# Attention, routing and two feed-forward layers on one core: new transitions at the first and last pair, output rows copied by two engines, the last group in halves

**Trace summary.** One profiled execution on the slowest core, in us unless ns is written; L12 is line 12 of the kernel. 1 busy time (PEld: TensorE's weight loads), 2 busy tenths in 40 slices (PEclk: granted clock), 3 DMA queues, 4 the chain that ended last, 5 costly groups with the idle time before them and its releaser, 6 DMA issues.

```text
span 958.4 us, 22353 instructions
## 1 busy us (share of the span) xinstructions
PE 855.8 (89%) x7748; PEld 789.6 (82%) x7748; DVE 780.2 (81%) x2081; ACT 496.4 (52%) x1092; POOL 167.2 (17%) x186
## 2 busy tenths in 40 slices
PE   5999999932599999999999999999999999999894
PEld 3777777721589989998998899899989988999894
DVE  4777777746589988989898899889898988996683
ACT  3667666600237723862573377238525732772662
POOL 2233334441002020102102010201021020103001
PEclk9999999965699999999999999999999999999998
DMA  5665667669123032003301220320033012203000
GB/s 107 174 152 151 153 185 208 179 225 304 47 83 95 1 112 88 23 0 111 111 0 45 94 83 0 111 88 23 1 110 111 0 57 95 70 0 103 9 1 24
DMA packets 117614, 84.64 MB, mean 88 GB/s; under 512 B 77136, under 2 KB 101712, under 8 KB 117456
## 3 DMA queue, kind: packets, MB, share of 16 engines
q1 hardware_dynamic: 101824, 58.51, 21.4%
q0 software_dynamic: 15760, 25.75, 9.2%
HBM read 71.08 MB, written 13.11 MB: 88 GB/s over the span
## 4 chain that ended last, share of the span: by engine, by line
PE 62%; DVE 20%; issue 8%; DMA 4%; ACT 3%; SPq 1%; POOL 1%; DVEq 1%; ACTq 0%; POOLq 0%
PE pS L1289 11%; PE pS L1291 9%; PE pS L1290 9%; PE pT L1289 3%; PE pT L1290 3%; PE pT L1291 3%; PE pS L376 2%; PE pO L1013 2%; DVE g_lo L1560 2%; PE pX L368 2%; DMA qn<-in_q_l 2%; PE pO L396 2%; PE pS L444 2%; DVE ge L879 2%; DVE num L1581 1%
## 5 line engine op out<-in xcount | busy, mean ns | idle before, releaser
L1289 PE MATMUL pS<-x_hi,win_hi 128*128 128x272 f32 x512 | 150.0, 293 | 3.7 <-DVE x_lo L1555 3.0
L1291 PE MATMUL pS<-x_hi,win_lo 128*128 128x272 f32 x512 | 148.2, 289 | 0.0
L1290 PE MATMUL pS<-x_lo,win_hi 128*128 128x272 f32 x512 | 147.5, 288 | 0.0
L1708 POOL DMA_INDIRECT out<-orow,number x32 | 45.1, 1411 | 382.8 <-DVE orow L1672 333.0
L1289 PEld LDWEIGHTS pS<-x_hi,win_hi 128*128 128x128 f32 x512 | 96.4, 188 | 6.1 <-DVE x_lo L1555 4.5
L1290 PEld LDWEIGHTS pS<-x_lo,win_hi 128*128 128x128 f32 x512 | 96.4, 188 | 0.0
L1291 PEld LDWEIGHTS pS<-x_hi,win_lo 128*128 128x128 f32 x512 | 96.3, 188 | 0.0
L1289 PE MATMUL pT<-g_hi,wout_hi 128*128 128x272 f32 x256 | 75.4, 295 | 16.0 <-DVE g_lo L1560 16.0
L1289 PE MATMUL pS<-x_hi,w_hi 128*128 128x272 f32 x256 | 81.5, 318 | 0.6 <-DVE w_lo L1225 0.6
L1683 POOL DMA_INDIRECT xrow<-x_rows,number_next x32 | 38.2, 1193 | 243.3 <-DVE number_next L986 206.9
L1434 ACT ACTIVATE h_hi<-pS 128x272 fp32r<-128x272 f32 x64 | 25.4, 397 | 104.7 <-PE pS L1291 104.5
(11 more groups left out here) (251 smaller groups left out, 2652.2 us busy)
## 6 DMA issues: line engine op xcount, KB each, us to landing
w_raw<-in_moe_w SPq DMA_DIRECT2D x64, 512.0 KB, 4.7
kn<-in_k_l SPq DMA_DIRECT2D x32, 128.0 KB, 2.5
qn<-in_q_l SPq DMA_DIRECT2D x32, 128.0 KB, 2.9
vn<-in_v_l SPq DMA_DIRECT2D x16, 256.0 KB, 3.9
x_rows<-o_sb SPq DMA_DIRECT2D x16, 256.0 KB, 2.3
stage<-in_moe_w_in POOLq DMA_DIRECT2D x8, 512.0 KB, 5.1
stage<-in_moe_w_out POOLq DMA_DIRECT2D x8, 512.0 KB, 4.9
wout_low<-stage_lo POOLq DMA_DIRECT2D x8, 512.0 KB, 3.1
```

The source lines that it names most:

```text
L1289: nc.tensor.matmul(dst, hi, x_hi, start=start, stop=False)
L1290: nc.tensor.matmul(dst, hi, x_lo, start=False, stop=False)
L1291: return nc.tensor.matmul(dst, lo, x_hi, start=False, stop=stop)
L1708: nc.gpsimd.indirect_dma_start(out, bass.IndirectOffsetOnAxis(number[:, s:s + 1].bitcast(U32), 0), orow[s][:, :], None).then_inc(s_send, 16)
```

**Starting point.**

| what | value |
| --- | --- |
| time, median of 3 | 960.1 us (959.39 to 960.1) |
| the profiled execution | 960.45 us, span 958.4 us |
| busy: TensorE, its weight loads | 855.8 us (89%), 789.6 us (82%) |
| busy: VectorE, ScalarE, GpSimd | 780.2 us (81%), 496.4 us (52%), 167.2 us (17%) |
| mean granted clock | 0.966 |
| attention, start to routing | 0 to 206 us |
| first routing round, to the first product of an expert | 206 to 246 us |
| eight turns | 246 to 958 us |
| TensorE's wait for xg | 7.3 us, once |

**Computes.**

```python
# attention: 4 batches, 8 heads, 512 local + 32 global tokens, head size 64, window 32
out_g = sm(scale * q_g @ k_all.T) @ v_all
s_ll = np.where(mask, scale * q_l @ k_l.T, -1e9)      # mask: |i - j| <= 32
out_l = sm(concat([scale * q_l @ k_g.T, s_ll])) @ concat([v_g, v_l])
x = concat([out_g, out_l]).transpose(0, 2, 1, 3).reshape(2304, 512)

# routing: greedily by falling logit, cap = 288 tokens for each expert
logits = x @ w_gate
for tok, e in order(-logits):
    if assigned[tok] < 0 and counts[e] < cap: assigned[tok] = e; counts[e] += 1
for e in range(8):
    y[mask_e] = np.maximum(x[mask_e] @ w1[e], 0) @ w2[e]        # 512 -> 1024 -> 512

h = y @ w_in                                                   # 512 -> 2048
g = (a0 + a1*h + a2*h**2 + a3*h**3) / (1 + |b0|*|h| + |b1|*h**2 + 1e-6)
out = g @ w_out                                                # 2048 -> 512
```

**Change tried.** Start: the queries of the first pair are loaded by ScalarE's DMA queue; coef is loaded behind the other loads; the three transpositions of the first pair go to pX, pO and pT, and VectorE copies qT. End of attention: xg is loaded ahead of the last pair's outputs, but for the last 128 columns of the last batch, which are copied from og_sb; the last transposition and copy are apart. Turns: the first routing steps and w1_low piece 4 change places, x2_low(0) goes behind number_members, write_list goes behind late(0), the first high and low parts of g go behind num and ahead of the second group, the last group's high and low parts are made in halves, and ScalarE copies output rows 1 and 3. The waits that guard reused memory are set to match (those of the last stores and the declarations of semaphores are left out here).

```diff
@@ -275,8 +276,8 @@
-        def load_qk(sp, n, par):
-            for dst, src in ((kn, k_l), (qn, q_l)):
+        def load_qk(sp, n, par, which=((kn, k_l), (qn, q_l))):
+            for dst, src in which:
                 for h in range(2):
@@ -308,9 +309,11 @@
             for n in range(2):
-                load_qk(sp, n, n)
                 if n == 0:
+                    load_qk(sp, 0, 0, ((kn, k_l),))
                     load_global(sp, 0)
+                else:
+                    load_qk(sp, n, n)
                 load_v(sp, n, n)
@@ -318,6 +321,8 @@
                         sp.dma_start(wg2[rows, :, h * E:(h + 1) * E], gates[rows, :, :]).then_inc(s_wgate, 16)
+            sp.dma_start(coef[:, 0:4], ra.partition_broadcast(P)).then_inc(s_coef, 16)
+            sp.dma_start(coef[:, 4:6], rb.partition_broadcast(P)).then_inc(s_coef, 16)
@@ -337,6 +342,11 @@
+                if last == PAIRS - 1:
+                    sp.wait_ge(s_ogst[0], 16 * (PAIRS // 2) + 1)
+                    for b in range(B):
+                        cols = DM if b < B - 1 else DM - P
+                        sp.dma_start(xg[b * SG:(b + 1) * SG, 0:cols], x_dram[b * S:b * S + SG, 0:cols]).then_inc(s_xg, 16)
                 sp.wait_ge(s_o, n + 2)
@@ -345,14 +355,14 @@
             both_parities(sp, body)
+            sp.wait_ge(s_og, PAIRS + 1)
+            for h in range(2):
+                sp.dma_start(xg[(B - 1) * SG:B * SG, DM - P + h * D:DM - P + (h + 1) * D], og_sb[1][h * SG:(h + 1) * SG, :])\
+                    .then_inc(s_xglast, 16)
             send_global(PAIRS - 1, 1)
-            for par in range(2):
-                sp.wait_ge(s_ogst[par], 16 * (PAIRS // 2) + 1)
-            for b in range(B):
-                sp.dma_start(xg[b * SG:(b + 1) * SG, :], x_dram[b * S:b * S + SG, :]).then_inc(s_xg, 16)
         def attention_pe(pe):
-            def turn(par, kind, loaded, use, given):
+            def turn(par, kind, loaded, use, given, home=pX):
@@ -365,9 +375,9 @@
                     for i in range(NI):
-                        last = nc.tensor.transpose(pX[:, i * P:(i + 1) * P], src[:, i, :], identf[:, :])
+                        last = nc.tensor.transpose(home[:, i * P:(i + 1) * P], src[:, i, :], identf[:, :])
                 else:
-                    last = nc.tensor.transpose(pX[:, 0:P], kqgn[:, 2 * par:2 * par + 2, :], identf[:, :])
+                    last = nc.tensor.transpose(home[:, 0:P], kqgn[:, 2 * par:2 * par + 2, :], identf[:, :])
                 last.then_inc(s_xp, 1)
@@ -416,7 +426,7 @@
             for kind in range(3):
-                turn(0, kind, 1, kind, 1)
+                turn(0, kind, 1, 0, 1, (pX, pO, pT[1])[kind])
             pe.wait_ge(s_xe, 3)
@@ -482,12 +492,18 @@
             for c in range(HP):
-                t = nc.tensor.transpose(pX[:, c * P:(c + 1) * P], xg[:, c * P:(c + 1) * P], identf[:, :])
-            t.then_inc(s_gxt, 1)
+                if c == HP - 1:
+                    pe.wait_ge(s_xglast, 32)
+                home = pX[:, c * P:(c + 1) * P] if c < HP - 1 else pT[0][:, 0:P]
+                t = nc.tensor.transpose(home, xg[:, c * P:(c + 1) * P], identf[:, :])
+                if c >= HP - 2:
+                    t.then_inc(s_gxt, 1)
             pe.wait_ge(s_gxe, 1)
             for c in range(HP):
+                if c == HP - 1:
+                    pe.wait_ge(s_gxe, 2)
                 t = nc.tensor.matmul(pO[:, 0:E], xT_tile[:, c * P:(c + 1) * P], wg_sb[:, c, :], start=c == 0, stop=c == HP - 1)
@@ -529,7 +545,6 @@
             keys(0, 0)
-            queries(0, 1)
             for i in range(2):
@@ -554,16 +569,18 @@
             act.wait_ge(s_gxt, 1)
-            copy(xT_tile[:, :], pX[:, :]).then_inc(s_gxe, 1)
+            copy(xT_tile[:, 0:DM - P], pX[:, 0:DM - P]).then_inc(s_gxe, 1)
+            act.wait_ge(s_gxt, 2)
+            copy(xT_tile[:, DM - P:DM], pT[0][:, 0:P]).then_inc(s_gxe, 1)
-            def globals_(par, use):
+            def globals_(par, use, home=pX):
                 dve.wait_ge(s_xp, use + 1)
-                copy(kT[par][:, :, P:P + SG], pX[:, 0:SG].unsqueeze(1).to_broadcast([P, NI, SG]))
-                nc.vector.tensor_scalar(qgT[par][0:D, 0, :], pX[0:D, SG:2 * SG], SCALE, None, ALU.mult)
-                nc.vector.tensor_scalar(qgT[par][D:P, 1, :], pX[D:P, SG:2 * SG], SCALE, None, ALU.mult).then_inc(s_xe, 1)
+                copy(kT[par][:, :, P:P + SG], home[:, 0:SG].unsqueeze(1).to_broadcast([P, NI, SG]))
+                nc.vector.tensor_scalar(qgT[par][0:D, 0, :], home[0:D, SG:2 * SG], SCALE, None, ALU.mult)
+                nc.vector.tensor_scalar(qgT[par][D:P, 1, :], home[D:P, SG:2 * SG], SCALE, None, ALU.mult).then_inc(s_xe, 1)
@@ -586,7 +603,9 @@
             dve.wait_ge(s_zero, ZEROS)
-            globals_(0, 2)
+            dve.wait_ge(s_xp, 2)
+            nc.vector.tensor_scalar(qT[0][:, :], pO[:, :], SCALE, None, ALU.mult).then_inc(s_xe, 1)
+            globals_(0, 2, pT[1])
             for i in range(2):
@@ -1193,7 +1217,13 @@
+        def copied(engine, e, name, i):
+
+            if name == "out" and i % 2 == 1:
+                engine.wait_ge(s_orow, e * 2 + (i // 2 + 1))
+
         def freed(engine, e, more, name, i):
+            copied(engine, e + 1, name, i)
             engine.wait_ge(s_free, e * len(TURNS) + (len(TAIL + OUTS) + turns(more).index((name, i)) + 1))
@@ -1204,6 +1234,7 @@
             earlier = max(n for n in range(mine) if set(BANKS[uses[n]]) & set(BANKS[name, i]))
+            copied(engine, e, *uses[earlier])
             engine.wait_ge(s_free, e * len(TURNS) + (earlier + 1))
@@ -1225,9 +1256,9 @@
-        COUNT_AT = {2: 0, 8: 1, 15: 2, 22: 3, 29: 4, 36: 5}
+        COUNT_AT = {2: 0, 9: 1, 15: 2, 22: 3, 29: 4, 36: 5}
         ANY_AT = {u + 2: j for u, j in COUNT_AT.items()}
-        SUM_AT, BEFORE_AT = 44, 59
+        SUM_AT, BEFORE_AT = 44, 58
         EARLY = (0, 1, 2, 3)
@@ -1375,9 +1406,10 @@
                 def outof(k):
-                    pe.wait_ge(s_gh, e * K + (k + 1))
-                    pe.wait_ge(s_gl, e * K + (k + 1))
                     for i in range(2):
+                        if i == 0 or k == K - 1:
+                            pe.wait_ge(s_gh, e * (K + 1) + (k + 1 + i))
+                            pe.wait_ge(s_gl, e * (K + 1) + (k + 1 + i))
                         j = 2 * k + i
@@ -1464,11 +1496,11 @@
                     if k >= 2:
-                        act.wait_ge(s_gl, e * K + (k - 1))
+                        act.wait_ge(s_gl, e * (K + 1) + (k - 1))
                     i, h = k % 2, pair(k)
                     nc.scalar.activation(habs[i][:, :, :], h, ACT.Abs, scale=coef[:, 4:5]).then_inc(s_abs, 1)
-                    if k >= 1:
+                    if k >= 2:
                         high(k - 1)
@@ -1477,10 +1509,16 @@
                     act.wait_ge(s_g, e * K + (k + 1))
-                    nc.scalar.activation(g_hi[k % 2][:, :, :], num[k % 2][:, :, :], ACT.Copy).then_inc(s_gh, 1)
+                    if k < K - 1:
+                        nc.scalar.activation(g_hi[k % 2][:, :, :], num[k % 2][:, :, :], ACT.Copy).then_inc(s_gh, 1)
+                    else:
+                        for i in range(2):
+                            nc.scalar.activation(g_hi[k % 2][:, i, :], num[k % 2][:, i, :], ACT.Copy).then_inc(s_gh, 1)
                     read_in(k)
+                    if k == 1:
+                        high(0)
                     i = k % 2
@@ -1507,7 +1545,13 @@
                         rectify(j)
-
+                else:
+                    act.wait_ge(s_number, E)
+                for s in range(1, NSUB, 2):
+                    filled(act, e, more, "out", s)
+                    nc.scalar.activation(orow[s][:, :], bank("out", s)[0:SUB, :], ACT.Copy).then_inc(s_orow, 1)
+
+            act.sem_inc(s_orow, 2)
             over_experts(act, body)
@@ -1522,6 +1566,8 @@
+            round_begin(dve, 1)
+            compare(dve, 1, 0)
             for n in range(2):
@@ -1532,9 +1578,6 @@
                 split_h(j)
-            round_begin(dve, 1)
-            compare(dve, 1, 0)
-            w1_low(dve, 4, 0)
@@ -1556,16 +1599,22 @@
                 def low(k):
-                    dve.wait_ge(s_gh, e * K + (k + 1))
-                    nc.vector.tensor_tensor(g_lo[k % 2][:, :, :], num[k % 2][:, :, :], g_hi[k % 2][:, :, :].bitcast(F32),
-                                            ALU.subtract).then_inc(s_gl, 1)
+                    if k < K - 1:
+                        dve.wait_ge(s_gh, e * (K + 1) + (k + 1))
+                        nc.vector.tensor_tensor(g_lo[k % 2][:, :, :], num[k % 2][:, :, :], g_hi[k % 2][:, :, :].bitcast(F32),
+                                                ALU.subtract).then_inc(s_gl, 1)
+                    else:
+                        for i in range(2):
+                            dve.wait_ge(s_gh, e * (K + 1) + (k + 1 + i))
```

(36 more changed lines are left out.)

**Estimate beforehand.** TensorE is 89% busy, so the change can win only at its stops. The terms 2.5 + 4.2 - 0.5 + 3 + 8 + 6.5 + 2 - 2 = 23.7 us take 960.1 to about 936.4 us, range 928 to 943.

**After the run.** Faster: a run takes 2.2% less time than it did.

The changed kernel takes 938.86 us (median of 4, 938.31 to 942.43) against 960.03 us before (959.39 to 960.10) on the same chip: 21.2 us less, a ratio of 0.9779 with a 95% interval of 0.9761 to 0.9798. The profiled execution took 938.4 us, its span is 936.3 us against 958.4.

The account below looks back on a forecast made before the run.

Parts of the forecast that it names:

- the transitions: Start and end of attention: 2.5 us won at the start, routing 4.2 us earlier, 0.5 given back by wout loads.
- the earlier first compare: First turn: the earlier compare wins 2 us.
- the 0.5: After attention: the wout loads start less early, which gives back 0.5 us.
- The copies: Turns: TensorE's wait for sat (7.9 us) ends when two copies and one w_lo leave its way, 6.5 us won.
- the low parts put behind the routing steps: Turns: w_lo pieces might come late, TensorE waiting 4 us in each of seven turns, 28 us more; slower had chance 0.02.
- The step that failed: First group of a turn: with the list behind num, num, g_hi and g_lo fit under TensorE's third group, 8 us won.
- The halves: Last group of a turn: the wait (about 0.85 us, 1.8 at the very end) loses 0.4 by halves, 3 us won.
- the loss that did not happen: Turns: the reordered x_lo gives back up to 0.38 us in each of seven turns, so 2 us lost.

**Why the prediction was right, though one step failed.**

The forecast was 936.4 us with a range of 928 to 943; measured were 938.9 us, 21.2 us less than before. The main cause of the gain is that TensorE stops less for VectorE and for two transfers, while its own work is unchanged: it was idle for 81.3 us of the span after, 102.6 before, and busy for 855.0 and 855.8. Four parts carry it, each measured by undoing it alone and known to one or two microseconds: the transitions at the first and last pair 7.0 us, ScalarE's two output copies 5.4, the last group in halves 4.5, the earlier first compare 4.3. The fifth part, the new order at the first group, carries nothing that can be told from noise (0.3 us).

- The transitions were forecast at 6.2 us (2.5 at the start, 4.2 at the end, 0.5 given back by later loads of wout); undone alone they cost 7.0 us. That routing would not wait for the logits but for GpSimd's last split of weights was right: the logits came at 196.51 us, routing at 199.32, with 2.64 us of waiting for that split. That is 6.9 us earlier than before, and the first product of an expert is 7.1 us earlier, so the 0.5 was not given back. The gain did not get lost in the wait for the first expert's rows, which stayed at 11.4 us (11.2 before). The first transposition began at 5.72 us for 7.40. The profile lists a further DMA queue after the change, with 0.26 MB, the queries of the first pair. The Trainium skill, page "DMA: Bandwidth & Descriptors", section "Queues, rings and completion order", says that SyncE and ScalarE each have a queue row of their own over the same 16 engines; the trace agrees as far as the further queue goes.
- The copies were forecast, together with one low part of weights put behind the routing step, at 6.5 us. The routing wait of 1.1 us in a turn did go. With the copies alone back on VectorE the kernel took 944.3 us, and its hidden groups took 14.75 us in a turn, as before (14.77; 13.93 after), although the weights' low part kept its new place. Of these 0.8 us the routing wait is 0.5; the rest is a stop for a low part of weights that came later. So the copies are worth 5.4 us beside the new place, and the new place shows no worth without them. The forecast feared that the low parts put behind the routing steps would come late; with the change TensorE waits for w_lo once, for 0.4 us, where it waited 2.0 us before.
- **The step that failed** is "with it behind, num, g_hi and g_lo fit under TensorE's third group: 8 waits of about 1.0, so 8". The wait at the first group fell from 1.1 to 0.6 us, not to nothing, and the time did not follow: with the old order put back alone the kernel took 939.1 us. VectorE works in program order, so putting the low part of the first group ahead of the second group's first operation makes that operation late. These are its rows of the second turn in the kernel before and, in the second fence, in the kernel after:

```profile
383.64 0.78 DVE L1567 SCALAR_TENSOR_TENSOR den<-den,coef,habs 128x544 f32<-128x544 f32 x1
...
384.45 0.72 DVE L1560 TENSOR_TENSOR g_lo<-num,g_hi 128x544 fp32r<-128x544 f32 x1
...
385.33 0.36 PE L1289 MATMUL pT<-g_hi,wout_hi 128*128 128x272 f32 x1 [1.09 <-DVE g_lo L1560]
```

```profile
370.73 0.73 DVE L1604 TENSOR_TENSOR g_lo<-num,g_hi 128x544 fp32r<-128x544 f32 x1
371.37 0.78 DVE L1616 SCALAR_TENSOR_TENSOR den<-den,coef,habs 128x544 f32<-128x544 f32 x1
...
371.60 0.36 PE L1320 MATMUL pT<-g_hi,wout_hi 128*128 128x272 f32 x1 [0.58 <-DVE g_lo L1604]
```

  Before, den of the second group begins 1.69 us ahead of TensorE's first product of the first group's output (383.64 to 385.33); after, 0.23 us ahead. From there to the end of the eight groups VectorE has hardly any slack to make this good: with the new order it is busy for 40.45 of 41.62 us in that stretch of the second turn. So what TensorE gains at the first group it pays at the last: in the third turn the stretch behind the first product of the output takes 41.62 us with the new order and 41.06 with the old one, and the stretch ahead of it 10.88 and 11.39. The two cancel.
- The halves were forecast at 3 us, and the wait at the last group does look untouched (0.85 us before, 0.89 after in all turns but the last). With the last group whole again and nothing else undone the kernel took 943.3 us, 4.5 more. Of this 3.7 us is waiting: num now ends 0.3 us before TensorE is ready for the last group, where it was 0.8 before, and the halves hide that. The rest is most likely the fall of TensorE's clock that followed the last wait of the last turn in that run's trace. A wait that looks the same on both sides was not proof that its edit did nothing.
- The earlier first compare was forecast at 2 us and is worth 4.3: with the compare put back alone the kernel took 943.1 us. The term was too small for the wait itself, which is 3.3 us, and it left out the clock: after such a wait the granted clock was 0.50 for some 3 us, which costs 1.7 us more, in the kernel before as in this run. The wait in the kernel before:

```profile
257.06 0.66 PE L1013 MATMUL pO<-ge,choice 128*8 128x32 bf16 x17 [3.33 <-DVE ge L879]
```

- The forecast took 2 us off for the reordered low parts of x2. Nothing shows as given back: these waits are 2.4 us in all, 3.0 before, and the x2 stretch is 15.06 us for 15.15. This part was not undone alone.

That the time fell into the range is luck in good part. The failed step was 7.7 us too high and the copies 1.1; the transitions (0.8), the halves (1.5), the compare (2.3) and the loss that did not happen (2) were together 6.6 us too low. With the failed step put right alone, the same sum would have given 944.1 us, outside the range of 928 to 943.

**What to carry to other kernels.**

A wait of TensorE is not won by making the engine that ends it start its next work later, where that engine has hardly any slack until the end of the stage: the wait comes back there. So look at what the reordered engine does next, add up the waits of the whole stage, and undo the edit alone before counting it. Moving small copies to an engine with room (two of 0.59 us on ScalarE for 0.68 on VectorE) gave 0.8 us in a turn, because VectorE was behind at that point. A stop of TensorE can cost more than its length, as its clock may fall behind it, so the longest stops are the first to shorten.

**What the runs showed of the hardware.**

- The granted clock showed two levels, 1.00 and 0.50 (2.4 and 1.2 GHz). Besides a long stretch at 0.50 around the first routing round, which in the kernel after ends at about 244 us, and one behind TensorE's last work, it fell only behind stops of TensorE, and each such fall in the turns cost 1.7 us. It fell after the wait of 3.3 us in the first turn of the kernel before; after four of the first seven waits at the last group (1.55 to 1.79 us) with that group whole and the semaphore raised by two; and after one wait of 1.79 us, but none of seven of 1.35 us, with it whole and the semaphore raised by one. The wait of 1.78 us in the last turn of the kernel before had no fall behind it (granted clock 1.00 from 942 to 948 us), nor had that of 1.88 us in the last turn of the run with the semaphore raised by two, so the length of the wait alone does not decide. The Trainium skill, page "TensorE: Matmul & The Clock Gate", section "Part 1: The HAM clock gate", says that the clock has only these two states and is set by how busy TensorE has been. The trace agrees on the two states; on the second it shows that each fall came behind a stop, and that stops of the same length had one or had none.
- In the run in which ScalarE raised a semaphore by two, VectorE's g_lo began 0.22 to 0.45 us after g_hi had ended (411.09 + 0.66 to 411.97, and 322.44 + 0.66 to 323.55). With the step of one it began 0.03 us after it (410.35 + 0.66 to 411.04). That the step is the reason was not tried apart from the rest of the edit.
